# The order of an expert tile's matrix products on TensorE, and the place of the weight splits

**Trace summary.** One profiled execution on the slowest core, in us unless ns is written; L12 is line 12 of the kernel. 1 busy time (PEld: TensorE's weight loads), 2 busy tenths in 40 slices (PEclk: granted clock), 3 DMA queues, 4 the chain that ended last, 5 costly groups with the idle time before them and its releaser, 6 DMA issues.

```text
span 824.8 us, 15898 instructions
## 1 busy us (share of the span) xinstructions
PE 767.7 (93%) x4941; PEld 688.7 (84%) x4942; DVE 339.3 (41%) x620; ACT 223.1 (27%) x384; POOL 128.6 (16%) x155
## 2 busy tenths in 40 slices
PE   3789999999999999999999996688999999999994
PEld 3658999999999999899999996666888888888883
DVE  5687542436432436522342223825534422362221
ACT  2642123103123013222021132024524422352221
POOL 4201120002020002010000041321212211211211
PEclk9899999999999999999999998699999999999998
DMA  8680404001405002200015001066332501111000
GB/s 172 226 224 2 87 1 116 1 1 30 86 0 114 0 20 49 47 10 19 0 31 204 21 11 35 1 239 226 140 129 93 194 27 51 35 35 51 33 13 8
DMA packets 67868, 57.32 MB, mean 69 GB/s; under 512 B 51485, under 2 KB 53149, under 8 KB 67841
## 3 DMA queue, kind: packets, MB, share of 16 engines
q1 hardware_dynamic: 64320, 47.52, 20.4%
q0 software_dynamic: 3520, 9.44, 3.5%
HBM read 48.73 MB, written 10.31 MB: 72 GB/s over the span
## 4 chain that ended last, share of the span: by engine, by line
PE 83%; DVE 9%; DMA 3%; issue 2%; ACT 2%; SPq 1%; DVEq 0%; ACTq 0%; POOL 0%; POOLq 0%
PE bank L517 33%; PE bank L654 14%; PE bank L631 14%; PE bank L483 4%; PE bank L498 3%; PE bank L435 3%; DVE kmax L885 2%; PE bank L642 2%; PE bank L527 2%; PE bank L461 2%; DMA kb<-in_k_dram 1%; PE bank L472 1%; PE bank L538 1%; PE bank L618 1%; DVE wc_l L1025 1%
## 5 line engine op out<-in xcount | busy, mean ns | idle before, releaser
L517 PE MATMUL bank<-u_h,wc_h 128*128 128x288 f32 x384 | 120.8, 315 | 0.6 <-DVE hid_l L991 0.6
L517 PE MATMUL bank<-hid_h,wc_h 128*128 128x288 f32 x384 | 116.4, 303 | 0.0
L517 PE MATMUL bank<-hid_l,wc_h 128*128 128x288 f32 x384 | 113.2, 295 | 0.0
L517 PE MATMUL bank<-u_h,wc_l 128*128 128x288 f32 x384 | 113.1, 294 | 0.0
L517 PE MATMUL bank<-u_l,wc_h 128*128 128x288 f32 x384 | 113.0, 294 | 0.0
L517 PE MATMUL bank<-hid_h,wc_l 128*128 128x288 f32 x384 | 112.9, 294 | 0.0
L754 ACT ACTIVATE hid_h<-bank 128x288 fp32r<-128x288 f32 x96 | 39.2, 410 | 230.3 <-PE bank L517 230.3
L991 DVE SCALAR_TENSOR_TENSOR hid_l<-bank,hid_h 128x288 fp32r<-128x288 f32 x96 | 43.3, 454 | 129.7 <-ACT hid_h L754 129.6
L517 PEld LDWEIGHTS bank<-u_h,wc_h 128*128 128x128 f32 x384 | 72.1, 188 | 2.7 <-DVE hid_l L991 1.5
L631 PE MATMUL bank<-w1s_h,xgT_h 128*128 (+1 forms) x172 | 71.2, 414 | 2.9 <-DVE xgT_l L1206 1.5
L517 PEld LDWEIGHTS bank<-u_l,wc_h 128*128 128x128 f32 x384 | 72.2, 188 | 0.9
(11 more groups left out here) (196 smaller groups left out, 1234.8 us busy)
## 6 DMA issues: line engine op xcount, KB each, us to landing
w1raw<-in_moe_w_dram SPq DMA_DIRECT2D x20, 512.0 KB, 4.5
w2raw<-in_moe_w_dram SPq DMA_DIRECT2D x20, 512.0 KB, 5.3
w_stage<-in_moe_w_ch_dram SPq DMA_DIRECT2D x8, 768.0 KB, 6.6
vb<-in_v_dram SPq DMA_DIRECT2D x32, 144.0 KB, 3.6
x_rows<-x1n SPq DMA_DIRECT2D x24, 192.0 KB, 2.1
kb<-in_k_dram SPq DMA_DIRECT2D x24, 144.0 KB, 3.5
qb<-in_q_dram SPq DMA_DIRECT2D x24, 144.0 KB, 3.4
kraw<-in_k_dram SPq DMA_DIRECT2D x2, 576.0 KB, 6.3
```

Source lines behind the costliest of these rows:

```text
L517: last = pe.matmul(to, lhsT, rhs, start=(m == 0), stop=(m == len(mms) - 1))
```

**Old kernel.**

| | us |
|---|---|
| median of 3 runs | 835.41 |
| lowest and highest | 833.18 and 837.47 |
| span of the profiled execution | 824.8 |
| TensorE busy in it | 767.7 (93%) |
| VectorE busy in it | 339.3 (41%) |
| ScalarE busy in it | 223.1 (27%) |
| TensorE busy in 600 to 700 us | 100.0 of 100 |

**Reference program.**

```python
def _moe2_ref(x, w_gate, w_local, w1, w2):      # x: [4, 576, 512], w1: [8, 512, 1024], w2: [8, 1024, 512]
    logits = np.einsum('bsd,de->bse', x, w_gate)
    local_gate = 1.0 / (1.0 + np.exp(-np.einsum('bsd,de->bse', x, w_local).squeeze(-1)))
    for b in range(B):
        prev_e = -1
        for s in range(S):
            fresh_e = int(np.argmax(logits[b, s]))
            if s == 0 or local_gate[b, s] < 0.5:
                e = fresh_e
            else:
                e = prev_e if prev_e >= 0 else fresh_e
            prev_e = e
            ls = logits[b, s] - logits[b, s].max()
            p = np.exp(ls)
            p /= p.sum() + 1e-09
            h = np.maximum(x[b, s] @ w1[e], 0.0)
            out[b, s] = p[e] * (h @ w2[e])

def reference(...):                              # everything is float32
    attn_out = _attn_ref(**attn_kwargs)          # linear attention, [4, 8, 576, 64]
    x = np.ascontiguousarray(attn_out.transpose(0, 2, 1, 3)).reshape(B, S, H * D)
    x = _moe_ref(x=x, **moe_kwargs)              # token mixer and channel mixer
    return _moe2_ref(x=x, **moe2_kwargs)         # routed experts
```

**Modification.** TensorE's program computes both halves of the hidden layer of one tile, then both halves of its output, with the transposes set between pieces of two chunks; nothing of the next tile but `x_turn` is done within a tile. In `output` the products with the high part of the activations come first and wait for that part alone (`hT_hi`), those with the low part come after and wait for `hT_done`. In the programs of ScalarE and VectorE the splits of the weights move behind the second `hT_out` of a tile, and on ScalarE `hs_out` of the first half moves to the front of its own tile.

```diff
--- before.py
+++ after.py
@@ -618,20 +618,21 @@
                     last = pe.transpose(bank[4][:, c * P:(c + 1) * P], xg[:, c * P:(c + 1) * P], ident[:, :])
                 last.then_inc(xgT_ready, 1)
 
-            def hidden(t, n, half, again):
-
-                if half == 0:
+            def hidden(t, n, half, chunks, again):
+
+                if half == 0 and chunks[0] == 0:
                     pe.wait_ge(xgT_done, t + 1)
-                if again:
+                if again and chunks[0] == 0:
                     pe.wait_ge(hs_done, 2 * t + half - 1)
-                for c in range(KD):
+                for c in chunks:
                     if half == 0:
                         pe.wait_ge(w_split, NU * n + c + 1)
                     for a, x in SPLIT:
                         last = pe.matmul(bank[half][:, :], xgT[a][:, c, :],
                                          w1s[x][:, bass.ds(n & 1, 1), c, half * 512:(half + 1) * 512].rearrange("p a n -> p (a n)"),
                                          start=(c == 0 and (a, x) == SPLIT[0]), stop=(c == KD - 1 and (a, x) == SPLIT[-1]))
-                last.then_inc(h_ready, 1)
+                if chunks[-1] == KD - 1:
+                    last.then_inc(h_ready, 1)
 
             def h_turn(t, half, again):
                 pe.wait_ge(hs_done, 2 * t + half + 1)
@@ -642,18 +643,24 @@
                     last = pe.transpose(bank[2 + half][:, c * P:(c + 1) * P], hs[:, f * P:(f + 1) * P], ident[:, :])
                 last.then_inc(hT_ready, 1)
 
-            def output(t, n, half, again):
+            def output(t, n, half, chunks, again):
+
+                if chunks[0] == 0:
+                    pe.wait_ge(hT_hi, 2 * t + half + 1)
+                    if half == 0 and again:
+                        pe.wait_ge(yo_done, t)
+                fs = [half * KF // 2 + c for c in chunks]
+                for f in fs:
+                    if f % 2 == 0:
+                        pe.wait_ge(w_split, NU * n + FU + f // 2 + 1)
+                    for x in range(2):
+                        pe.matmul(bank[5][:, :], hT[0][:, f, :], w2s[x][:, bass.ds(n & 1, 1), f, :].rearrange("p a n -> p (a n)"),
+                                  start=(f == 0 and x == 0), stop=False)
                 pe.wait_ge(hT_done, 2 * t + half + 1)
-                if half == 0 and again:
-                    pe.wait_ge(yo_done, t)
-                for c in range(KF // 2):
-                    f = half * KF // 2 + c
-                    if c % 2 == 0:
-                        pe.wait_ge(w_split, NU * n + FU + f // 2 + 1)
-                    for a, x in SPLIT:
-                        last = pe.matmul(bank[5][:, :], hT[a][:, f, :], w2s[x][:, bass.ds(n & 1, 1), f, :].rearrange("p a n -> p (a n)"),
-                                         start=(f == 0 and (a, x) == SPLIT[0]), stop=(f == KF - 1 and (a, x) == SPLIT[-1]))
-                if half == 1:
+                for f in fs:
+                    last = pe.matmul(bank[5][:, :], hT[1][:, f, :], w2s[0][:, bass.ds(n & 1, 1), f, :].rearrange("p a n -> p (a n)"),
+                                     start=False, stop=(f == KF - 1))
+                if fs[-1] == KF - 1:
                     last.then_inc(y_ready, 1)
 
             def version_of(t):
@@ -667,18 +674,18 @@
             last.then_inc(probs_ready, 1)
             keep_warm(50)
             x_turn(0)
-            hidden(0, 0, 0, again=False)
 
             def tile(t, again):
                 n = version_of(t)
+                hidden(t, n, 0, (0, 1, 2, 3), again)
+                hidden(t, n, 1, (0, 1), again)
                 h_turn(t, 0, again)
-                hidden(t, n, 1, again)
+                hidden(t, n, 1, (2, 3), again)
                 x_turn(t + 1)
-                output(t, n, 0, again)
+                output(t, n, 0, (0, 1), again)
                 h_turn(t, 1, again)
-                next_n = version_of(t + 1)
-                hidden(t + 1, next_n, 0, again=True)
-                output(t, n, 1, again)
+                output(t, n, 0, (2, 3), again)
+                output(t, n, 1, (0, 1, 2, 3), again)
 
             tile(0, again=False)
             with pe.Fori(1, NT) as t:
@@ -845,19 +852,16 @@
 
             act.wait_ge(routed, 3)
             xgT_out(0)
-            hs_out(0, 0)
 
             def tile(t, again):
+                hs_out(t, 0)
+                weights = next_weights(t)
                 hT_out(t, 0)
-                weights = next_weights(t)
                 hs_out(t, 1)
                 xgT_out(t + 1)
-                units(t + 1, weights, 0, (0, 1), again)
-                units(t + 1, weights, 1, (4, 5), again)
                 hT_out(t, 1)
-                units(t + 1, weights, 0, (2, 3), again)
-                units(t + 1, weights, 1, (6, 7), again)
-                hs_out(t + 1, 0)
+                units(t + 1, weights, 0, (0, 1, 2, 3), again)
+                units(t + 1, weights, 1, (4, 5, 6, 7), again)
                 units(t + 1, weights, 2, (4, 5, 6, 7), again)
 
             tile(0, again=False)
@@ -1225,14 +1229,12 @@
             xgT_out(0)
 
             def tile(t, again):
+                weights = next_weights(t)
                 hT_out(t, 0)
-                weights = next_weights(t)
                 xgT_out(t + 1)
-                units(t + 1, weights, 0, (0, 1))
-                units(t + 1, weights, 1, (4, 5))
                 hT_out(t, 1)
-                units(t + 1, weights, 0, (2, 3))
-                units(t + 1, weights, 1, (6, 7))
+                units(t + 1, weights, 0, (0, 1, 2, 3))
+                units(t + 1, weights, 1, (4, 5, 6, 7))
                 if not again:
 
                     dve.wait_ge(probs_ready, 1)
```

**After the run.** The edit cost 0.75% of the run time.

The kernel became slower: 841.56 us (median of 10 runs, 839.68 to 847.48) against 835.75 us (10 runs, 829.18 to 840.68). The ratio is 1.0075, with a 95% interval from 1.0044 to 1.0105, that is 3.7 to 8.8 us.

A forecast was written before the change was run, and what follows sets the result against it. The prediction took TensorE to set the pace in the expert tiles. The vanished block and shorter waits, 2.76 + 2.4 = 5.2 us, came off 835.4 us to give 830.2 us, range 826.5 to 835.

The forecast's parts named there:

- The vanished block: Behind the last tile: twelve TensorE products for a tile that does not exist disappear, 2.76 us less.
- The waits of the first two tiles: TensorE's 3.43 us of idle time in tiles 0 and 1 shrinks to about 1 us, 2.4 us gained.
- the later changes of expert: Three later tiles: one set of weight splits each, 4.6 us of VectorE in 12.4 us, should stay covered.
- Moving work between engines gives nothing in a steady tile: Expert tiles: TensorE's chain has hardly a gap, so only vanished products or TensorE waits save time; no term in the sum.
- the strongest way to the other side: TensorE's loop end: 0.5 us exposed in each of 20 rounds, 10 us added, 840 us; slower by over 0.5%: 0.11.

**Why the prediction was wrong.**

**The vanished block: right.** Before the change the first half of the next tile's hidden layer was computed behind the last tile as well, 2.76 us of products on the path to the end. After it they are gone, and the head of the tiles is 2.76 us shorter by them when measured to the output of the second tile.

**The waits of the first two tiles: right in kind, smaller in size.** The forecast was that of 3.43 us of idle time about 1 us stays, 2.4 us gained, with the output of the second tile still held for 0.9 us by the scaling of the first tile's output behind four weight splits. That wait came and was 1.57 us long, a new one of 0.33 us for gathered rows came with it, and 2.06 us stayed: 1.37 us gained in the idle rows that the forecast counted. Counted by the time to the output of the second tile, less the vanished block, the gain was 2.18 us, so the error does not decide the outcome. That the later changes of expert stay covered was right: the tiles with them averaged 12.83 to 12.90 us, like the others.

**"Moving work between engines gives nothing in a steady tile": this step failed.** The sum held no term for the steady tiles, and there the kernel lost 8.12 us over 19 tiles, 12.43 to 12.85 us each. This is the main cause of the measured outcome: the end of TensorE's loop over tiles, with branch, live flag (does the tile exist), test and version load (which copy of the weights it uses), is now followed directly by a matrix product, where four transposes and their 0.44 us had stood. The first product comes 0.30 us late at most of the 20 loop ends and the second a further 0.10 us. Two runs show it. With the same order of products and only the loop cut elsewhere, so that an iteration begins with the transposes again, the time was 834.8 us and the tiles were 5.9 us shorter. With TensorE's loop written out, without branch and test, it was 834.9 us and the tiles were 6.9 us shorter. In both the late start was gone altogether, and with it part of the forecast gain showed in the tiles, which took 2.7 and 3.7 us less than before the change. The medians against runs of the kernel before gave ratios of 0.9966 (0.9928 to 1.0004) and 0.9983 (0.9968 to 0.9998), so little of it is clear of the scatter. The prediction had this mechanism, with 0.5 us in each of 20 rounds and 840 us in the end, as the strongest way to the other side. It left it out of the sum. The trace of before shows no gap at the loop's end, but it could not show one: the transposes stood there and covered it. In the changed kernel four added transposes of a constant at that place started on time, and the product behind them too, though a tile then took 12.99 us.

**What the prediction did not see at all.** The change also moved four register reads of ScalarE from behind an eviction of the transposed hidden layer to ahead of it. They take about 2 us, and TensorE now has only six products and the transposes of the next tile's rows, 1.8 us, until it needs that eviction. In the kernel after this costs up to 0.2 us a tile, 0.05 us on average; with the larger gap taken away it was 0.2 us in most of the late tiles. Moved back, in the kernel with the loop written out, the reads held up the next eviction instead, and the tiles took 4.6 us more: in the new order 2 us of reads fit neither right ahead of this eviction nor right behind it. A place that no run tried is behind the last eviction of a tile: where no weights are split, ScalarE idles 6.33 us there before the next tile's first one.

**What stays open.** The tiles explain 3.2 us; the medians differ by 5.8 us, with an interval that begins at 3.7. The rest lies ahead of the tiles or in the scatter: in eight traces the tiles began anywhere from 544.9 to 560.7 us, under code that does not differ there. A kernel whose tiles behaved like those of after, with the version register merely read first, had a ratio of 1.0046, for which the tiles alone (4.1 us longer than before) would give 1.005. Its traced execution took 834.0 us with the tiles beginning at 548.3 us, and its ten runs went from 833.4 to 844.5. This speaks for scatter, but it does not settle it. Also open is which instruction makes TensorE's sequencer late. The version load in front was not enough without the branch, its place before or after the test made no difference, and transposes behind all of these started on time. A fetch of instructions at each loop end is not it: the instruction queue moved 35 packets in the trace of after, 35 in one trace of before and 17 in the other, and 26 in the kernel with the version read first, which had the same 20 late starts. How the delay is shared between the branch, the two loads, the waits and the address arithmetic of the first product was not measured singly.

**What to carry to other kernels.**

At the end of a loop the engine's program pays for branches, flags and register loads; here a saturated TensorE did not hide all of it when a product with an address from a fresh register followed, and hid it when four transposes with constant addresses stood there first. Before reordering a loop body, look at which instructions stand at the cut, and move the cut rather than the order: the same new order with the cut ahead of the transposes was 6.7 us faster than with it ahead of the products (medians of separate groups of runs; the tiles alone 5.9 us). An absent gap in a trace is no proof that a cost is absent; ask what is covering it. Register reads of a helper engine are work like any other (2 us for four), and in a tighter order they need a place where the engine idles.

**What the runs showed of the hardware.**

Four reads of single values into registers of ScalarE left 1.94 us between two evictions that waited for nothing else (up to 2.49 us in early tiles), and 2.12 us of idle time stood ahead of the eviction in the order where they came first, so about 0.5 us each as an estimate.
The channel mixer's loop, three rounds long, showed two gaps of TensorE of 4.5 to 4.8 us, one iteration (125.5 us) apart, put down to "issue". They were there in the trace of after and in the second trace of before, and absent in the first trace of before. Of the other five kernels four had two, of 2.9 to 4.8 us, and one (the version register read first) had one, of 2.8 us. The instruction-fetch queue of the page goes with them; before, first trace:

```profile
q8 instruction: 17, 0.28, 0.1%
```

after, and with the same line also the second trace of before:

```profile
q8 instruction: 35, 0.57, 0.3%
```

The kernel with one gap had 26 packets in this queue; the two with the tile loop written out, longer programs, had two gaps and 47. The same skill section says that a taken branch whose target is outside the loaded window stalls until a page is fetched. The two gaps at a distance of one iteration agree with that; that the same kernel on the same code runs with them at one time and without them at another, 12.5 us apart, is shown here and not explained.
